# High halves of keys moved to ScalarE, first loads on one queue, and a new order of steps in a fused attention and MoE kernel

### What is the reference?

```python
def _attn_ref(q, k, v):
    scores = scale * np.matmul(q, k.transpose(0, 1, 3, 2))
    scores = np.where(block_i >= block_j, scores, -1e9)      # blocks of 64
    attn = np.exp(scores - np.max(scores, axis=-1, keepdims=True))
    attn = attn / (np.sum(attn, axis=-1, keepdims=True) + 1e-09)
    return np.matmul(attn, v)

def _moe_ref(x, w_in, w_out, g_ln):
    h = x @ w_in
    solu = h * softmax(h)
    ln = (solu - mean) / np.sqrt(var + 1e-06) * g_ln
    return ln @ w_out

def _moe2_ref(x, w_in, w_out):
    h = x @ w_in
    return (h * np.tanh(np.log1p(np.exp(h)))) @ w_out
```

### What was edited?

The high halves of the columns 256 to 575 of the first batch's keys are made by ScalarE, in four new steps of `k_high`; VectorE makes the low halves only. ScalarE no longer issues loads: the sync queue issues, in this order, the first keys of pairs 0 and 1, the first queries, the first keys of pairs 2 and 3, the second queries. The first unit of scores waits for the low halves of the keys pair by pair of pairs, not for all of them. The list of identity transposes and all nominal times are new. For the later batches the splitting of keys stays as it was.

```diff
-WARM = (33, 20, 58, 13, 8, 37, 23, 17,)
+WARM = (22, 25, 50, 11, 9, 11, 57,)
...
-    "k_high": [(1,)],
+    "k_high": [(1,)] + [(2 + n,) for n in range(PAIRS)],
...
-        "warm": (150, 890, 1222, 1974, 2278, 3737, 4248, 4599),
+        "warm": (150, 761, 1152, 1812, 2037, 3576, 3788),
...
-        "q_low": (621, 1762, 2868, 6593, 7845, 12433, 12703, 14732, 14792, 20104, 26170, 26742, 33759, 34345, 40323,
+        "q_low": (621, 1556, 2693, 6135, 7809, 12005, 13070, 13408, 18648, 19957, 25574, 26322, 33405, 33820, 40494,
...
-        "k_high": (608,),
-        "k_first": (490, 681),
+        "k_high": (490, 839, 1998, 2587, 2779),
+        "k_first": (425, 556),
...
-        "k_split": (944, 1400, 1822, 3385, 9955, 10667, 11579, 12035, 20929, 24048, 24445, 25618, 40653, 41010,
+        "k_split": (940, 2139, 2653, 3522, 9725, 10430, 11326, 11783, 20671, 23723, 24444, 25216, 40180, 40729,
...
             load_first(0, kf, 0, k_first_in)
+            load_q(0)
+            load_first(0, kf, 1, k_first_in)
             load_q(1)
...
-                if b == 0 and tile == 0:
-                    pe.wait_ge(k_lo_done, 2)
-                elif tile == (0 if b else 2):
+                if tile == (0 if b else 2):
                     pe.wait_ge(k_lo_done, keys_split(4 * b + pairs[-1]))
...
                 for j, p in enumerate(pairs):
+                    if u == 0 and p % 2 == 0:
+                        pe.wait_ge(k_lo_done, p // 2 + 1)
...
-            def k_halves(hi, lo, raw, n):
-                dve.tensor_scalar(hi, raw, S_Q, None, ALU.mult).then_inc(k_hi_done, 1)
-                dve.wait_ge(k_hi_done, n)
-                dve.scalar_tensor_tensor(out=lo, in0=raw, scalar=S_Q, in1=hi, op0=ALU.mult,
-                                         op1=ALU.subtract).then_inc(k_lo_done, 1)
...
             def k_split(n):
                 z, p = n % 2, n % 4
                 cols = slice(FIRST_KEYS if n < PAIRS else 0, SEQ)
-                dve.wait_ge(k_in[z], 16 * (n // 2 + 1))
-                wait(dve, s_done, PER_BATCH * (n // 4) - 3 + p if n >= 4 else 0)
-                k_halves(k_hi[:, p, cols], k_lo[:, p, cols], k_raw[:, z, cols], keys_split(n))
+                if n >= PAIRS:
+                    dve.wait_ge(k_in[z], 16 * (n // 2 + 1))
+                    dve.wait_ge(s_done, PER_BATCH * (n // 4) - 3 + p)
+                if n >= PAIRS:
+                    dve.tensor_scalar(k_hi[:, p], k_raw[:, z], S_Q, None, ALU.mult).then_inc(k_hi_done, 1)
+                dve.wait_ge(k_hi_done, keys_split(n))
+                dve.scalar_tensor_tensor(out=k_lo[:, p, cols], in0=k_raw[:, z, cols], scalar=S_Q, in1=k_hi[:, p, cols],
+                                         op0=ALU.mult, op1=ALU.subtract).then_inc(k_lo_done, 1)
...
             def k_high(j):
+                if j >= 2:
+                    n = j - 2
+                    act.wait_ge(k_in[n % 2], 16 * (n // 2 + 1))
+                    act.activation(k_hi[:, n, FIRST_KEYS:SEQ], k_raw[:, n % 2, FIRST_KEYS:SEQ], ACT.Copy, scale=S_Q).then_inc(k_hi_done, 1)
+                    return
...
-            act.dma_start(q_raw[:, 0, 0:PAIRS * P], q[0, :, 0:PAIRS * P]).then_inc(q_in[0], 16)
-            act.dma_start(solu[:, 0, 512:1024], kf[1]).then_inc(k_first_in[1], 16)
             act.preload_act_table_set(EXP_SET)
```

More of the change, by code:

```diff
@@ L277 @@
 TIMES = {
-        "warm": (150, 890, 1222, 1974, 2278, 3737, 4248, 4599),
-        "score": (754, 822, 1154, 1923, 2227, 3381, 4221, 4855, 5209, 5863, 6217, 9193, 9533, 10941, 11779, 12251,
[3 rows of a table removed]
-        "max": (843, 1027, 1294, 2015, 2623, 3919, 4674, 4963, 5313, 5991, 6773, 9369, 9680, 11381, 11873, 12340,
[3 rows of a table removed]
-        "exp": (888, 917, 946, 975, 1003, 1038, 1072, 1106, 1140, 1180, 1272, 1369, 1660, 1700, 1779, 1864, 2099,
[9 rows of a table removed]
-        "invert": (1154, 1516, 2101, 2311, 3145, 4600, 5426, 5514, 6218, 7472, 9153, 9747, 10412, 11814, 12230,
[3 rows of a table removed]
@@ L301 @@
[L301 to L305, removed]
[7 rows of a table removed]
-        "low": (1483, 1556, 1729, 1904, 1937, 1976, 2279, 2512, 2545, 2584, 2823, 2928, 3339, 4136, 4760, 4910,
[7 rows of a table removed]
@@ L321 @@
-        "turn": (1641, 2029, 2637, 3078, 4203, 4977, 5670, 6366, 7486, 7986, 9562, 10165, 10681, 12244, 12579,
[3 rows of a table removed]
-        "value": (2101, 2775, 3165, 3710, 4592, 6293, 6344, 7331, 8728, 10005, 10072, 11154, 11199, 12807, 13211,
[3 rows of a table removed]
-        "x_high": (2239, 2863, 3253, 6952, 10160, 13319, 13945, 16476, 20346, 21564, 28073, 28826, 33979, 35894,
-        41719, 44713, 45419, 48759, 50630, 56174, 57590),
-        "x_low": (2339, 2981, 3306, 7227, 10221, 13392, 14057, 16538, 20408, 21626, 28221, 28888, 34564, 35955,
@@ L339 @@
-        42056, 44086, 47028, 47837),
-        "k_high": (608,),
-        "k_first": (490, 681),
[L342 to L348, removed]
-        "k_split": (944, 1400, 1822, 3385, 9955, 10667, 11579, 12035, 20929, 24048, 24445, 25618, 40653, 41010,
@@ L350 @@
-        41518, 41907),
-        "v_split": (1213, 2015, 3145, 4209, 11222, 11814, 12875, 13446, 25278, 26661, 27286, 28076, 42381, 42969,
-        43540, 44146),
-        "g_scale": (1133,),
-        "load_w": (166, 502, 840, 792, 888, 1861, 2326, 2934, 2838, 3388, 3754, 4352, 5326, 5886, 6006, 5838, 6054,
-        6576, 7014, 6720, 7687, 8187, 8724, 9763),
-        "w_high": (687, 1496, 1909, 2004, 2321, 2569, 3439, 3623, 3854, 4198, 4404, 4882, 5840, 6334, 6559, 6653,
-        6796, 7151, 7567, 7662),
@@ L358 @@
-        "w_low": (1616, 2165, 2399, 2709, 3014, 3608, 4005, 5136, 5639, 5878, 6104, 6366, 6479, 6660, 6886, 7000,
-        7113, 7499, 7732, 8031),
-        "w2_split": (8145, 8758, 9369, 10150),
-        "solu_in": (2420, 2593, 2852, 2939, 3026, 3242, 3441, 3571, 8805, 8934, 9064, 9267, 10293, 10423, 10552,
[6 rows of a table removed]
-        "softmax_exp": (3330, 3949, 9692, 10976, 16881, 17469, 24385, 24976, 31269, 32003, 38438, 39047, 45939,
-        46489, 53276, 53938, 60414, 61233),
-        "weigh": (3467, 4339, 9815, 11099, 17003, 17616, 24634, 25316, 31392, 32183, 38560, 39227, 46062, 46668,
@@ L371 @@
-        53398, 54284, 60536, 61355),
-        "squares": (3745, 4498, 9967, 11251, 17156, 17785, 24787, 25666, 31544, 32335, 38713, 39379, 46214, 46821,
-        53551, 54457, 60688, 61508),
-        "variance": (3872, 4627, 10150, 11239, 17204, 18180, 25025, 25854, 31532, 32476, 38701, 39917, 46202, 47089,
-        53539, 54538, 60677, 61496),
-        "root": (4108, 4686, 10209, 11393, 17321, 18251, 25137, 25912, 31818, 32645, 38888, 40144, 46356, 47175,
-        53807, 54599, 60849, 61650),
@@ L378 @@
-        "norm_ln": (4189, 4293, 4806, 5267, 10281, 11448, 17457, 18299, 25185, 26039, 31991, 32693, 39036, 40192,
-        46477, 47223, 53926, 54647, 60897, 61698),
-        "ln_high": (4300, 4352, 4977, 5319, 10419, 11585, 17594, 18648, 25571, 26300, 32195, 32903, 39239, 40329,
-        46680, 47396, 54296, 55323, 61100, 61835),
-        "ln_low": (4480, 4540, 5076, 5454, 10964, 11701, 17882, 18756, 25740, 26408, 32323, 33045, 39367, 40437,
-        46809, 47724, 54425, 55432, 61221, 61943),
@@ L384 @@
-        "turn_ln": (4554, 4696, 5150, 5528, 11092, 11829, 18018, 18884, 25868, 26536, 32451, 33318, 39495, 40565,
-        46937, 47851, 54553, 55656, 61349, 62071),
-        "solu_out": (4931, 4998, 5065, 5132, 5289, 5356, 5423, 5490, 5557, 5624, 5691, 5758, 5939, 6006, 6073, 6140,
[9 rows of a table removed]
-        "table": (6429, 8883, 13596, 16119, 21435, 23826, 28649, 30935, 35709, 37919, 43243, 45238, 50381, 52539,
-        56910, 59928, 61685),
-        "mish_in": (6404, 6535, 6666, 6797, 6929, 7060, 7191, 7538, 7669, 7800, 7931, 8063, 8194, 8325, 8456, 8587,
[9 rows of a table removed]
@@ L408 @@
-        "mish": (6748, 6999, 7359, 7870, 8043, 8330, 8503, 8770, 14236, 14498, 14760, 15023, 15285, 15547, 15809,
[4 rows of a table removed]
-        "g_high": (7099, 7246, 7818, 7931, 8105, 8391, 8564, 8831, 14546, 14598, 14848, 15084, 15346, 15608, 15871,
[4 rows of a table removed]
-        "g_low": (7287, 7672, 7971, 8258, 8431, 8698, 8871, 9044, 14611, 14672, 14914, 15150, 15412, 15674, 15936,
[4 rows of a table removed]
-        "mish_out": (7409, 9397, 9606, 9736, 9866, 10149, 10812, 11015, 11261, 11390, 11520, 11649, 11852, 11982,
[9 rows of a table removed]
-        "copy_out": (11680, 12689, 18743, 20243, 26123, 30888, 32816, 34734, 40096, 43695, 48711, 51688, 55418,
@@ L434 @@
-        56862, 61930, 62860, 67197, 68234),
-        "store": (12367, 13419, 19085, 21590, 27057, 30952, 33949, 35209, 41120, 44209, 48982, 51752, 56426, 57230,
-        62272, 62924, 67261, 68298),
+        "warm": (150, 761, 1152, 1812, 2037, 3576, 3788),
+        "score": (562, 693, 1084, 1760, 2201, 2876, 3767, 4502, 4960, 5617, 6083, 8732, 9410, 10929, 11521, 11992,
[3 rows of a table added]
```

(74 more changed lines are left out.)

### Where does the old version spend its time?

How to read it: one execution, slowest core, us unless ns; L and a number is a source line. 1 busy time by engine, 2 the same in 40 slices (tenths; PEclk the granted TensorE clock), 3 DMA queues, 4 the chain that set the end, 5 groups by cost and what they waited for, 6 DMA issues and landing times.

```text
span 695.5 us, 15533 instructions
## 1 busy us (share of the span) xinstructions
PE 679.3 (98%) x6545; PEld 461.1 (66%) x6545; DVE 384.0 (55%) x787; ACT 379.8 (55%) x805; POOL 67.2 (10%) x90
## 2 busy tenths in 40 slices
PE   8889999999999999999999999999999999999998
PEld 7568764687448854884478556874687458845873
DVE  6999977753875268225753487537633753251110
ACT  7797864675665455245645564647554644442230
POOL 3110083310000003200000001400000000000000
DMA  8999947763287115600761057511732183003000
GB/s 310 200 253 230 240 123 136 156 137 62 47 151 123 37 37 103 168 1 16 128 146 31 1 107 156 111 41 37 146 47 46 32 140 89 1 14 78 1 1 30
DMA packets 157430, 68.12 MB, mean 98 GB/s; under 512 B 143792, under 2 KB 146352, under 8 KB 157360
## 3 DMA queue, kind: packets, MB, share of 16 engines
q1 hardware_dynamic: 157072, 66.61, 45.1%
q10 hardware_dynamic: 288, 0.52, 0.2%
HBM read 26.74 MB, written 4.72 MB: 45 GB/s over the span
## 4 chain that ended last, share of the span: by engine, by line
PE 78%; DVE 8%; DMA 7%; SPq 3%; ACT 2%; issue 1%; ACTq 0%; DVEq 0%
PE banks L889 25%; PE banks L908 21%; PE banks L853 11%; PE banks L871 11%; DMA pT<-halves 5%; PE banks L824 4%; PE banks L794 3%; DVE halves L1007 2%; SPq L671 2%; DVE nmax L981 1%; PE banks L783 1%; PE banks L915 1%; DMA own_raw<-w 1%; ACT halves L1180 1%; DMA lnT<-ln_split 1%
## 5 line engine op out<-in xcount | busy, mean ns | idle before, releaser
L889 PE MATMUL banks<-x2T_hi,WH 128*128 128x256 f16 x576 | 157.1, 273 | 3.3 <-DVE x2T_lo L1083 1.8
L889 PE MATMUL banks<-x2T_lo,WH 128*128 128x256 f16 x576 | 157.0, 273 | 0.0
L889 PE MATMUL banks<-x2T_hi,WL 128*128 128x256 f16 x576 | 157.0, 273 | 0.0
L908 PE MATMUL banks<-WH,gT_hi 128*128 128x512 f16 x288 | 109.4, 380 | 0.0
L908 PE MATMUL banks<-WH,gT_lo 128*128 128x512 f16 x288 | 109.2, 379 | 0.0
L908 PE MATMUL banks<-WL,gT_hi 128*128 128x512 f16 x288 | 109.2, 379 | 0.0
L1092 DVE SCALAR_TENSOR_TENSOR gT_lo<-gbuf,gT_hi 128x512 f16<-128x512 f32 x72 | 53.9, 761 | 93.3 <-ACT gT_hi L1251 93.3
L1166 ACT ACTIVATE prob<-banks,nmax 128x64 f32<-128x64 f32 (+8 forms) x144 | 74.3, 525 | 49.4 <-DVE nmax L981 46.4
L1244 ACT ACTIVATE gbuf<-banks 128x512 f32<-128x512 f32 x72 | 42.9, 596 | 98.6 <-PE banks L889 97.3
L871 PE MATMUL banks<-lnT,WH 128*128 128x256 f16 (+1 forms) x640 | 96.2, 262 | 0.1
L871 PE MATMUL banks<-lnT,WL 128*128 128x256 f16 (+1 forms) x320 | 80.6, 262 | 0.0
(11 more groups left out here) (97 smaller groups left out, 984.2 us busy)
## 6 DMA issues: line engine op xcount, KB each, us to landing
w_raw<-w SPq DMA_DIRECT2D x12, 512.0 KB, 5.0
out<-osb SPq DMA_DIRECT2D x18, 256.0 KB, 2.8
q_raw<-q SPq DMA_DIRECT2D x15, 256.0 KB, 3.7
k_raw<-k SPq DMA_DIRECT2D x12, 288.0 KB, 4.0
ln_raw<-w SPq DMA_DIRECT2D x6, 512.0 KB, 4.6
v_raw<-va SPq DMA_DIRECT2D x12, 256.0 KB, 2.8
own_raw<-w SPq DMA_DIRECT2D x4, 512.0 KB, 6.8
solu<-w SPq DMA_DIRECT2D x2, 512.0 KB, 6.2
```

Source lines behind the costliest of these rows:

```text
L889: mm = pe.matmul(banks[:, MI_BANK[n % 2], G * j:G * (j + 1)], w2i(b, c, m), (x2T_hi, x2T_lo)[a][:, c], start=(c == 0 and i == 0), stop=(c ...
L908: mm = pe.matmul(banks[:, MO_BANK[i]], (gT_hi, gT_lo)[a][:, m, P * i:P * (i + 1)], w2o(b, m), start=(m == 0 and term == 0), stop=(m == F2C ...
```

### How fast was the old version?

| | |
|---|---|
| time, median of 3 | 697.31 us (696.28 to 698.43) |
| profiled execution, its own time | 697.27 us |
| its span in the profile | 695.5 us |
| TensorE (PE) matmuls busy | 679.3 us, 98% |
| VectorE (DVE) busy | 384.0 us, 55% |
| ScalarE (ACT) busy | 379.8 us, 55% |
| GpSimd (POOL) busy | 67.2 us, 10% |
| granted TensorE clock, mean | 1.00 |

### Faster or slower?

New time over old: 0.9958, so close to no change.

| | before | after |
|---|---|---|
| time, median of 7 runs each | 697.46 us (696.28 to 698.79) | 695.35 us (694.22 to 695.81) |
| ratio after to before | | 0.9958, 95% interval 0.9938 to 0.9977 |
| profiled execution, its own time | 697.27 us | 695.77 us |
| its span | 695.5 us | 694.0 us |
| TensorE busy | 679.3 us | 678.7 us |

The change made the kernel faster, by 2.1 us between the medians and 2.9 us by the ratio. The profiled executions differ by 1.5 us only; the one of after is the second slowest of its seven.

What follows compares the result with a forecast made beforehand. TensorE bounds from about 80 us, VectorE the start before it. VectorE's 2.4 us less ScalarE's 0.5 us, and something between that and 2.7 us for the rest of the new order, became 2.5 us: 694.8 us, range 692.3 to 697.6 us.

Steps and rivals of the forecast that it cites:

- Steps of VectorE taken away: Start, before about 80 us: VectorE limits, so moving four high halves of keys off it saves 1.4 us nearly one for one.
- On ScalarE the four: Start: ScalarE takes on four key steps, each 0.40 us; three stand at later places, so 0.5 us is charged.
- First scores earlier: Start, path to first scores: second queries' low half out of the way, 0.60 us, plus wait by pairs; 1.0 us or so.
- Fewer transposes: Start, TensorE: 24 fewer identity transposes are 2.7 us less filling, some of which stood on the chain of waits.
- The way to the other side: Later steps: new order makes TensorE wait, 1% of 280 us eats the gain, about 698.0 us; 0.13 for over 0.3% slower.

### Why was the prediction right in its number and wrong in its reasons?

The time was forecast as 694.8 us and came out at 695.35 us; the direction and the size of the gain were right. The sum behind it was not, so the number came out by luck.

**What the gain was.** The main cause is the new order of the steps, in the table of nominal times. With that table and its list of transposes alone, and all else as before, the kernel took 694.48 us, 0.9944 of the kernel before, against 0.9958 for the whole change. The largest single piece that was found is one step of six matmuls of the second MLP's output. It now stands where TensorE had waited 1.42 us, near 650 us, for ScalarE and VectorE to split x2 for the last group. Moved there in the kernel before it gave a ratio of 0.9978, or 1.5 us; moved back in the kernel after it left 0.9974, or 1.1 us less gain. The change as a whole gained 2.1 us by the medians and 2.9 us by the ratio, so roughly half of the gain comes from other places of the new order, and no run shows which. The prediction did not look at the last group at all.

**Steps of VectorE taken away.** The prediction took 1.4 us for the four high halves of keys that move to ScalarE, since VectorE was full. This is the step that failed. With these four put back on VectorE alone the kernel took 695.34 us, the same time, and the second MLP began at 66.0 us, not later than the 66.5 us of the kernel after. Whether the move would have gained something under the old order was not tried. An engine that is busy all the time is not by that alone the one whose every step delays TensorE. Part of what fills it here, such as the splitting of weights, is needed later, and the order decides what is delayed. On ScalarE the four took 1.9 us; the prediction had 1.6 us.

**First scores earlier.** The prediction took 1.0 us for the second keys' low half going ahead of the second queries', and for the wait by pairs. Where it acts that was right: the first row maximum began at 7.78 us and not at 8.83 us. But the scaling of the probabilities behind it began at 13.98 us and not at 12.66 us, since a weight split of 2.10 us had been put ahead of it. Without the new loads and the wait by pairs, and with the keys on VectorE, the second MLP began at 66.9 us, 0.4 us from the kernel after. In the profiles of two kernels with the same steps up to there it began at 66.6 and 67.3 us, so 0.4 us is within what varies. In the time nothing shows of this term either: with the keys on VectorE in both, the kernel took 695.34 us with the new loads and this wait and 694.48 us without them.

**Fewer transposes.** The prediction read 24 fewer transposes, 2.7 us, as TensorE saying the same. Taken out of the kernel before by themselves they gave a ratio of 0.9997 (0.9968 to 1.0026), and the second MLP began at 69.1 us, not earlier than the 68.6 us before. TensorE was idle for 2.0 us more between 40 and 60 us instead: the transposes had stood on the chain of waits without setting the start.

**The lead of the start, and what was left of it.** The second MLP did begin 2.1 us earlier, and the new order alone gives 1.7 us of that, both read from single profiles in which this point varies by some tenths of a microsecond. Which of the early steps does it was not tried. In the profiled execution of after nothing of the lead was left at 110 us: TensorE is without a matmul for 1.77 us less from there to the end, and the span is 1.5 us shorter. It went into a wait of 1.97 us for a mish, against 1.54 us before, and 1.56 us of lower clock. With the new order alone, where the clock did not fall, the same sum leaves 0.9 us: the span is 2.6 us shorter than before, and 1.7 us of that arise after 110 us (6.74 us without a matmul before, 5.04 us there). The stretch between 74 and 86 us hangs on the last weights: a load of them waits in the sync queue behind a transposing transfer whose issue takes 5.40 us. The new order put it there; in the kernel before it went out at 64.87 us, ahead of the same transfer, and in the kernel after at 70.86 us. With the mish put ahead of the split of late weights the wait of 1.97 us became two waits, 2.95 us together, and the kernel took 696.87 us.

**The way to the other side.** The prediction named the new order of the later steps as what could eat the gain. It was the right place to look, and the sign was the other one. Its price for that way doesn't follow from its terms: 694.8 us and 1% of 280 us are 697.6 us, not 698.0 us.

**The granted clock.** Of the 45 executions of the kernel before in the two later groups of runs, 22 had a mean granted clock of 0.998 or lower and took 699.0 us on average, and 20 had 1.000 and took 696.9 us. Of the kernel after one in seven was below 1.000, and of the new order alone one in six. Part of the gain between medians may be that fewer executions meet the lower clock; how much was not measured. Most of it is there without that. At 1.000 alone the kernel after averaged 695.2 us (six executions) and the kernel before 696.9 us (20), not side by side. Side by side and at 1.000 alone, the new order alone averaged 694.2 us (five) and the kernel before 697.1 us (ten), and the kernel before with the six matmuls moved averaged 695.4 us (seven) against 696.6 us (ten). A lower mean clock did not always come with a longer time: with the four high halves back on VectorE all six executions were below 1.000, and the median was still 695.34 us.

### What carries over to other kernels?

In a kernel whose bounding engine is busy for 98%, look at each of the few waits that this engine still has, the last stage included, and ask which independent step of its own could stand there: six matmuls in another place were worth 1.1 to 1.5 us, and four steps of a full engine taken away nothing that could be measured. Before a term is taken for relieving a full engine, check what its list holds: if it mixes urgent steps with work for later, another order may already give what taking a step away would give, as here, where the move added nothing to the new order. Follow a lead to the next shared limit, here the load of the last weights, before counting it at the end.

### What did the runs show of the hardware?

TensorE's granted clock fell from its level of 2.4 GHz to that of 1.2 GHz shortly after TensorE took up work again behind a wait, and came back within a few microseconds: after a wait of 1.97 us matmuls of 128x256 went out every 0.21 us from 76.95 to 80.15 us. It did so too after a wait of 2.32 us near 18 to 20 us with the keys back on VectorE (granted clock 0.62 from 20 to 22 us), and, with 24 transposes fewer, after one of 3.8 us near 40 us (0.50 from 44 to 46 us) and one of 2.29 us that ended at 86.89 us (0.53 from 88 to 90 us). It did not after every such wait: in the profiles with the six matmuls moved back and with the new order alone, waits of 1.91 and 1.94 us before the same step as the one of 1.97 us were followed by no fall, nor was one of 1.96 us at 42.44 us in the kernel before. The Trainium skill, "TensorE: Matmul & The Clock Gate", section "What's actually happening", says that a gate ahead of the array passes part or all of the clock's pulses by how busy TensorE has been of late. The traces agree as far as the clock falls here only behind waits. By that rule the transposes of an identity, whose results nobody reads, could help to keep the clock up. The kernel with 24 fewer of them had the widest spread, 693.54 to 702.77 us, and a mean clock of 0.998 or lower in nine of 12 executions, against 12 of 23 of the kernel before beside it; so few executions don't show it.

The issue of a transposing transfer took 1.23 us of the sync queue in some cases and 5.40 us (after) and 5.92 us (the new order alone) in others, and the loads of weights behind it went out only then.
